# Which engine subtracts the rounded half of the hidden activations

## The diff under test

GpSimd no longer makes `g_lo`. VectorE makes it with the same instruction, for the step before, right behind each step's SiLU (and once in the first step behind the last block). In the second block's first step TensorE gets a wait for all pieces of the first weights' rest, which GpSimd makes. The waits of the subtraction on `l2_done` and `g_hi_done` stand for the same events as before.

```diff
@@ GpSimd, step @@
-                    if ffn:
-                        need(eng, l2_done, i - 1)
-                        eng.wait_ge(g_hi_done, i + 1)
-                        eng.tensor_tensor(g_lo[:, f % 2, :], g_raw[:, f % 2, :], g_hi[:, f % 2, :].bitcast(F32),
-                                          ALU.subtract).then_inc(g_split, 1)
@@ VectorE @@
+            def rest_of_g(i, f):
+                need(eng, l2_done, i - 2)
+                eng.wait_ge(g_hi_done, i)
+                eng.tensor_tensor(g_lo[:, 1 - f % 2, :], g_raw[:, 1 - f % 2, :], g_hi[:, 1 - f % 2, :].bitcast(F32),
+                                  ALU.subtract).then_inc(g_split, 1)
@@ VectorE, step @@
                     if ffn:
                         silu(i, f)
+                    if (ffn and not (isinstance(i, int) and i == 0)) or (route and not ffn and f == 0):
+                        rest_of_g(i, f)
@@ TensorE, step @@
+                    if isinstance(it, int) and it == 2 and f == 0:
+                        eng.wait_ge(lo_split, FIRST_PIECES)
```

## The program it belongs to

```python
x = attention(q, k, v, mem_k, mem_v)        # 3072 tokens x 512
h = x @ w_in                                # 512 -> 2048
g = h * (1.0 / (1.0 + np.exp(-h)))          # SiLU
x = g @ w_out                               # 2048 -> 512
e_idx = np.argmax(x @ w_gate + modality_bias[modality_id], axis=1)
out[mask] = gate_w[mask, None] * (np.maximum(x[mask] @ w1[e], 0.0) @ w2[e])   # for each of 8 experts
```

## Baseline

| what | value |
|---|---|
| time, median of three runs | 953.08 us (952.19 to 955.15) |
| the profiled execution's own time | 953.04 us |
| span in its profile | 951.3 us |
| TensorE busy (matmul) | 937.5 us, 99% of the span |
| VectorE busy | 453.9 us, 48% |
| ScalarE busy | 300.4 us, 32% |
| GpSimd busy | 281.0 us, 30% |
| granted TensorE clock, mean | 0.996 of full speed |

### Its profile

One profiled execution on the slowest core, in us unless ns is written; L12 is line 12 of the kernel. 1 busy time (PEld: TensorE's weight loads), 2 busy tenths in 40 slices (PEclk: granted clock), 3 DMA queues, 4 the chain that ended last, 5 costly groups with the idle time before them and its releaser, 6 DMA issues.

```text
span 951.3 us, 17661 instructions
## 1 busy us (share of the span) xinstructions
PE 937.5 (99%) x5956; PEld 816.7 (86%) x5957; DVE 453.9 (48%) x1117; ACT 300.4 (32%) x612; POOL 281.0 (30%) x284
## 2 busy tenths in 40 slices
PE   7999999999999999999999999999999999999997
PEld 6889888888888888888888899988888888888885
DVE  5433485386276368357548438546522422222221
ACT  4563332323333232233233223342321422222221
POOL 3785222322322322232232234232212221221221
PEclk9999999999999999999999999999999999999999
DMA  9952112022121213213211012233411101111111
GB/s 333 351 193 71 49 53 100 35 100 82 53 100 52 85 51 100 84 51 100 85 50 39 30 56 72 90 90 106 142 47 46 36 33 44 44 44 44 44 39 41
DMA packets 31449, 77.72 MB, mean 82 GB/s; under 512 B 5407, under 2 KB 5407, under 8 KB 31232
## 3 DMA queue, kind: packets, MB, share of 16 engines
q1 hardware_dynamic: 22256, 56.68, 17.2%
q0 software_dynamic: 5904, 13.57, 4.5%
q10 hardware_dynamic: 3200, 6.34, 2.0%
HBM read 63.82 MB, written 13.02 MB: 81 GB/s over the span
## 4 chain that ended last, share of the span: by engine, by line
PE 96%; DMA 1%; ACT 1%; SPq 1%; issue 1%; POOL 1%; DVE 0%; ACTq 0%; DVEq 0%; POOLq 0%
PE bank L1369 29%; PE bank L1355 28%; PE bank L1581 15%; PE bank L1428 15%; PE bank L1333 3%; PE bank L1592 2%; PE bank L1305 2%; PE bank L1417 1%; PE bank L1316 1%; DMA lent_g<-k_ctx 1%; ACT prob_bd L709 0%; PE bank L1393 0%; POOL w_lo L614 0%; SPq L387 0%; PE bank L1406 0%
## 5 line engine op out<-in xcount | busy, mean ns | idle before, releaser
L633 POOL TENSOR_TENSOR g_lo<-g_raw,g_hi 128x384 fp32r<-128x384 f32 x128 | 142.6, 1114 | 387.0 <-ACT g_hi L803 387.0
L1355 PE MATMUL bank<-x_hi,w_hi 128*128 128x384 f32 x512 | 172.5, 337 | 0.3 <-issue 0.3
L1355 PE MATMUL bank<-x_hi,w_lo 128*128 128x384 f32 x512 | 172.4, 337 | 0.0
L1355 PE MATMUL bank<-x_lo,w_hi 128*128 128x384 f32 x512 | 172.4, 337 | 0.0
L793 ACT ACTIVATE g_raw<-bank 128x384 f32<-128x384 f32 x128 | 62.8, 491 | 339.5 <-PE bank L1355 338.5
L962 DVE SCALAR_TENSOR_TENSOR g_raw<-g_raw,bank 128x384 f32<-128x384 f32 x128 | 70.8, 553 | 187.5 <-ACT g_raw L793 185.3
L1369 PE MATMUL bank<-w_hi,g_hi 128*128 128x512 f32 x384 | 157.3, 410 | 0.4 <-POOL g_lo L633 0.4
L1369 PE MATMUL bank<-w_hi,g_lo 128*128 128x512 f32 x384 | 151.8, 395 | 0.0
L1369 PE MATMUL bank<-w_lo,g_hi 128*128 128x512 f32 x384 | 151.3, 394 | 0.0
L974 DVE CUSTOM_DVE_ANT_0 products<-y_sb,wg_rows 128x512 f32<-128x512 f32 x168 | 136.8, 814 | 4.5
L1355 PEld LDWEIGHTS bank<-x_hi,w_hi 128*128 128x128 f32 x512 | 96.1, 188 | 6.3 <-issue 0.7
(11 more groups left out here) (181 smaller groups left out, 1149.4 us busy)
## 6 DMA issues: line engine op xcount, KB each, us to landing
k_in<-k_ctx SPq DMA_DIRECT2D x30, 384.0 KB, 4.4
q_bd<-q_t SPq DMA_DIRECT2D x29, 384.0 KB, 3.3
v_in<-v_ctx SPq DMA_DIRECT2D x29, 384.0 KB, 4.2
w_raw<-w SPq DMA_DIRECT2D x8, 1024.0 KB, 5.2
token_rows<-y_sb ACTq DMA_DIRECT2D x8, 774.0 KB, 4.0
w_raw<-w_out SPq DMA_DIRECT2D x4, 1024.0 KB, 12.5
w_raw<-w_in SPq DMA_DIRECT2D x3, 1024.0 KB, 9.9
wg_rows<-w_gate_t SPq DMA_DIRECT2D x1, 2048.0 KB, 14.2
```

The costliest lines, as they stand in the source:

```text
L633: eng.tensor_tensor(g_lo[:, f % 2, :], g_raw[:, f % 2, :], g_hi[:, f % 2, :].bitcast(F32), ALU.subtract).then_inc(g_split, 1)
L1355: mm = eng.matmul(h_bank[f % 2][:, 0:BLOCK], a, b, start=(k == 0 and n == 0), stop=(k == KC - 1 and n == 2))
```

## Timing with the edit

The edit cost 1.2% of the run time.

The changed kernel takes 965.13 us (median of five runs, 960.95 to 967.81) against 953.53 us before: a ratio of 1.0115, 95% interval 1.0096 to 1.0134. It is slower by about 1.2%. The profiled execution took 967.81 us with a span of 965.9 us, 14.6 us longer than the span before; all profile rows of the changed kernel are from it. It is the slowest of the five, so the sums from its rows come to 14.6 us and not to the 11.6 us between the medians.

What follows compares the result with a forecast made beforehand. It took TensorE, with matmuls busy for 99% of the span, to set the time. Minus 0.4 us at the start plus a few tenths in the densest steps made no change: 952.9 us, between 950.9 and 957.5.

Steps and rivals of the forecast that it cites:

- The subtractions that leave GpSimd are nearly all off the path: GpSimd's 142.6 us of subtractions: TensorE waits for them once, 0.4 us, so at most that can come back.
- Minus 0.4 us at the start, plus a few tenths in the densest steps: Sum of the forecast over TensorE's start wait and VectorE's delay in dense steps: no change, 952.9 us.
- the estimate of 0.5 us and 64 us: VectorE's 128 added subtractions, estimated at 0.5 us each from a SiLU of the same columns at 0.55 us.
- The rival: Steps 3 to 10: VectorE nearly full, lag passes 2.65 us, TensorE stalls; about 960 us; slower by over 0.3%: chance 0.20.

## Looking back

### Why the prediction was wrong

**The main cause.** The moved subtraction had been what held GpSimd's queue back. Without it, the three scatters of the last dense block go out 2.56 us ahead of a 1 MB load of expert weights, where they had gone 3.80 us behind it; the load lands after 18.1 us where it took 5.0, ScalarE waits for it in order, TensorE stands still for 8.0 us and then works at half clock. With these scatters alone held back, and all of VectorE's new work kept, the kernel took 956.8 us and not 965.13; in the kernel before, with these scatters alone moved ahead, it took 961.78 us and not 954.11. That is the larger part of the loss shown from both sides.

**The subtractions that leave GpSimd are nearly all off the path, so only TensorE's 0.4 us wait can change — true of the work, and the step that failed.** It priced the subtraction by who waits for its result. It left out what stands behind it in program order on the same engine: its wait for g_hi, 3.29 us in the step that matters, was also the wait of the scatters behind it. A term for transfers that start earlier was missing altogether; the runs put it at 7.7 us for the three scatters of the last block alone.

**Minus 0.4 us at the start, plus a few tenths in the densest steps — right for VectorE, with a small miss at the start.** With the scatters of every block back in their places and the subtraction on VectorE, the kernel took 953.58 us, a ratio of 1.0001 (0.9987 to 1.0016) to before. The subtraction measured 561 ns, 71.8 us in all, against the estimate of 0.5 us and 64 us. At the start TensorE's wait for g_lo grew from 0.4 to 1.1 us and did not go.

**The rival: VectorE's lag passes the slack in steps 3 to 10, TensorE stalls, about 960 us — right direction, wrong mechanism.** Away from the start and the turn of the loop, no wait of TensorE for g_lo shows in any dense block; in the scoring step shown above, g_lo had 3.36 us to spare where it had 2.65. That rival's 960 us came near the measured time by chance.

**The turn of the loop** shows a second effect, whose price is not shown. In the changed kernel VectorE stood for 8.0 us without a cause that the profile shows, as its code for the next pair of blocks was due, and TensorE lost about 2 us there in the profiled execution. The early scatters bring the gap: it is 6.9 us with the last block's scatters alone held and 7.1 us with the load held behind them, and absent in the three kernels whose scatters go later at this place. With all scatters paced as before the kernel took 3.2 us less than with the last block's alone held. But only 0.3 us of that shows ahead of the load in the two profiles; more of it stands behind, where the one spent some 10 us at half clock and the other 3.4. Why the clock stayed low longer there is open. That the gap is slow instruction packets is read from their queues, not tried by itself: one queue's packets took 1.4 to 1.6% of the engines' time from 315 to 335 us in the three kernels with the gap and 0.7 to 0.8% in the three without, the other's 1.5 to 1.6% and 0.5 to 1.1%. The Trainium skill, "Runtime: NRT & Kernel Launch", section "Instruction fetch mechanics", says that a taken branch out of the pages at hand forces a DMA fetch before execution goes on; the gap fits that.

Left open: why 384 elements of 4 bytes hold up 1 MB for so long. The Trainium skill, "DMA: Bandwidth & Descriptors", section "Queues, rings and completion order", says that each DMA engine takes turns between the queues that have work, a packet at a time. The trace shows load and scatters under way together, at 58 to 72 GB/s from 624.65 to 630.65, but the packets of GpSimd's queue took only 2.1% of the engines' time from 617 to 640, while the load's own took 39.3% where they had taken 14.5%. So the time that the scatters' packets themselves took is too little to explain it; what made the load's packets slow, no run here shows.

### What to carry to other kernels

An instruction that is off the critical path may still be the pace of everything behind it in its engine's queue. Before taking one away, list what stands behind it, DMA issues above all, and ask which transfers then start earlier and what they meet. Where the old place was the good one, a wait on a semaphore keeps it at no cost: here the scatters on the old event brought the time back to 953.58 us.

### What the runs showed of the hardware

Three scatters of 128 elements of 4 bytes each slowed a 1 MB load from 5.0 to 18.1 us when they were issued ahead of it or with it, and hardly at all (4.9 and 5.3 us) when issued 2.5 and 4 us behind. The slowed load's own packets took 2.7 times as long. The scatters took 8.6 to 11.8 us to land with no such load beside them, so the load gains little by waiting for them. Three such scatters, issued 1.6 to 4.1 us before VectorE's last instruction ahead of a loop's turn ended, went with an 8.0 us gap behind that instruction. After TensorE had stood still from about 632.4, the granted clock fell to 0.50 before 638 and was still there when the stretch to 650 ended; before the change it was at 0.50 from 634 to 636 and back at 1.00 from 638.
